# Three load buffers in reordered attention rounds, and slot experts whose column groups take quarters of the first layer

**Profile.** The page is one execution under the profiler, slowest core; times in us unless marked ns, Lnnn a source line. Parts: engine busy times, 40 slices in busy tenths (PEclk is TensorE's granted clock), DMA queues, the critical chain, the costliest instruction groups (busy, mean ns, idle before and its releaser), DMA issues.

```text
span 1131.5 us, 15007 instructions
## 1 busy us (share of the span) xinstructions
PE 1077.7 (95%) x6267; PEld 833.7 (74%) x6267; DVE 507.2 (45%) x891; ACT 334.6 (30%) x741; POOL 145.3 (13%) x156
## 2 busy tenths in 40 slices
PE   6777878999999999999999999999999999999998
PEld 3556544477778877887788778877887788788887
DVE  4667754376345333533353335333533353335331
ACT  3636541241223222322241224122422241223120
POOL 4666611110002000200020002000200020002000
PEclk7688979989999999999999999999999999999999
DMA  8889827940022001200220012002200120000111
GB/s 241 222 255 256 272 91 309 428 154 1 1 75 75 1 1 75 75 1 1 75 75 1 1 75 75 1 1 75 75 1 1 75 75 1 1 1 28 47 45 49
DMA packets 16499, 93.50 MB, mean 83 GB/s; under 512 B 2352, under 2 KB 2736, under 8 KB 12336
## 3 DMA queue, kind: packets, MB, share of 16 engines
q1 hardware_dynamic: 15424, 77.86, 20.3%
q10 hardware_dynamic: 1008, 14.68, 3.6%
HBM read 87.82 MB, written 4.72 MB: 82 GB/s over the span
## 4 chain that ended last, share of the span: by engine, by line
PE 83%; DVE 2%; issue 0%; ACT 0%
PE banks L1289 24%; PE banks L1291 23%; PE banks L1290 23%; PE banks L1251 6%; PE banks L1233 1%; PE banks L1188 1%; PE banks L1166 1%; PE banks L1178 1%; PE banks L1241 0%; PE banks L1242 0%; PE banks L1095 0%; DVE h_lo L931 0%; PE banks L1102 0%; DVE hid_sum L865 0%; PE banks L1119 0%
## 5 line engine op out<-in xcount | busy, mean ns | idle before, releaser
L1289 PE MATMUL banks<-w_hi,h_hi 128*128 128x512 f32 x1152 | 457.1, 397 | 0.0
L1291 PE MATMUL banks<-w_hi,h_lo 128*128 128x512 f32 x1152 | 452.1, 392 | 0.0
L1290 PE MATMUL banks<-w_lo,h_hi 128*128 128x512 f32 x1152 | 450.0, 391 | 0.0
L931 DVE SCALAR_TENSOR_TENSOR h_lo<-banks,h_hi 128x512 fp32r<-128x512 f32 (+1 forms) x320 | 203.9, 638 | 472.9 <-ACT h_hi L665 472.9
L665 ACT ACTIVATE h_hi<-banks 128x512 fp32r<-128x512 f32 (+1 forms) x320 | 177.8, 556 | 608.2 <-PE banks L1251 608.2
L1289 PEld LDWEIGHTS banks<-w_hi,h_hi 128*128 128x128 f32 x1152 | 216.8, 188 | 57.7 <-issue 11.7
L1291 PEld LDWEIGHTS banks<-w_hi,h_lo 128*128 128x128 f32 x1152 | 216.6, 188 | 51.5
L1290 PEld LDWEIGHTS banks<-w_lo,h_hi 128*128 128x128 f32 x1152 | 217.0, 188 | 46.7
L506 POOL TENSOR_TENSOR w_lo<-ring,w_hi 128x512 fp32r<-128x512 f32 x32 | 49.6, 1567 | 764.9 <-ACT w_hi L658 764.5
L1251 PE MATMUL banks<-cT,tst 128*128 128x512 f32 (+1 forms) x320 | 121.2, 381 | 0.7 <-DVE h_lo L931 0.7
L955 DVE SCALAR_TENSOR_TENSOR acc<-banks,prob,acc 128x512 f32<-128x512 f32 x126 | 93.6, 742 | 18.2 <-PE banks L1291 18.2
(11 more groups left out here) (145 smaller groups left out, 585.2 us busy)
## 6 DMA issues: line engine op xcount, KB each, us to landing
ring<-in_wts SPq DMA_DIRECT2D x25, 2048.0 KB, 8.5
ring<-in_wts ACTq DMA_DIRECT2D x7, 2048.0 KB, 12.3
vwin<-in_vwin SPq DMA_DIRECT2D x16, 384.0 KB, 6.9
qk<-in_q SPq DMA_DIRECT2D x16, 288.0 KB, 5.3
qk<-in_k SPq DMA_DIRECT2D x32, 144.0 KB, 6.1
vraw<-in_vpool SPq DMA_DIRECT2D x16, 288.0 KB
out<-acc SPq DMA_DIRECT2D x18, 256.0 KB, 2.0
mask<-in_mask SPq DMA_DIRECT2D x1, 96.0 KB, 3.1
```

What stands on the lines that cost most here:

```text
L931: e.scalar_tensor_tensor(out=h_lo[:, g % 2, f, 0:w], in0=z_bank(g, f)[:, 0:w], scalar=0.0, in1=h_hi[:, g % 2, f, 0:w], op0=ALU.max, op1=AL ...
L1289: e.matmul(b[:, :], h_hi[:, g % 2, f, tile], w2_hi[:, f, :], start=(f == 0), stop=False)
L1290: e.matmul(b[:, :], h_hi[:, g % 2, f, tile], w2_lo[:, f, :], start=False, stop=False)
L1291: got = e.matmul(b[:, :], h_lo[:, g % 2, f, tile], w2_hi[:, f, :], start=False, stop=(f == FT - 1))
```

**Timings so far.**

| | before |
|---|---|
| median of three runs | 1130.41 us |
| profiled execution, its own time | 1133.33 us |
| profiled execution, span | 1131.5 us |
| TensorE busy | 1077.7 us (95%) |
| VectorE busy | 507.2 us (45%) |
| ScalarE busy | 334.6 us (30%) |
| GpSimd busy | 145.3 us (13%) |
| moved by DMA | 93.50 MB |

**Reference program.**

```python
# attention, B, H, S, DH = 4, 8, 576, 64: sm_attn on q, k, v averaged over 4 rows, repeated 4 times,
# plus attention masked to abs(row - column) < 4
x = (out_up + out_local)                      # -> (2304, 512)
# slot experts
logits = x @ phi                              # phi: 512 x 32
d = np.exp(logits - logits.max(0)); d /= d.sum(0) + 1e-09
slot_input = (d.T @ x).reshape(8, 4, 512)
for e in range(8):
    slot_out[e] = np.maximum(slot_input[e] @ w1[e], 0.0) @ w2[e]      # 512 -> 1024 -> 512
c = np.exp(logits - logits.max(1)); c /= c.sum(1) + 1e-09
x = c @ slot_out.reshape(32, 512)
# dense experts, P from 8 rounds of row and column scaling of exp(x @ w_gate)
for e in range(8):
    out += P[:, e:e + 1] * (np.maximum(x @ w1[e], 0.0) @ w2[e])
```

**Change tried.** The buffers of q and k, of vwin and of vraw become three each. The third q and k buffer lies in its own tile. The queue issues the loads of pair r + 3 in round r. The jobs of the slot logits get fixed places in the rounds (five places instead of four) in place of the queue, and GpSimd and VectorE take their work of a round in another order. Six weight units instead of seven are loaded in the rounds, in rounds 4, 7, 10, 12, 14 and 15. The warming matmuls between the last jobs are four of 512 columns in place of two of 128. In the slot experts each column group takes a quarter of the 1024 columns and sums over all input rows; ScalarE copies the result with the maximum, two transposes turn it, and VectorE copies it once. The clearing of hidT goes from GpSimd to ScalarE.

```diff
-NQK, NVW, NVR, NQP, NVP, NSM, NPL, NPT, WARM = 2, 2, 2, 2, 3, 3, 2, 2, 2
+NQK, NVW, NVR, NQP, NVP, NSM, NPL, NPT, WARM = 3, 3, 3, 2, 3, 3, 2, 2, 4
-PLACES = 4
-SOFT, RING = 2 * E, 7
-UNIT_SLOT = [2, 3, 4, 5, 6, 0, 1, 7, 8, 9] + [2, 3, 4, 5, 6, 7] + [u % 2 for u in range(SOFT)]
+PLACES = 5
+SOFT, RING = 2 * E, 6
+LOAD_AT = (4, 7, 10, 12, 14, 15)
+UNIT_SLOT = [2, 3, 4, 5, 0, 1, 6, 7, 8, 9] + [2, 3, 4, 5, 6, 7] + [u % 2 for u in range(SOFT)]
...
+    b0, i = B - 1, PAIRS - 1
+    late = [("x", i, 0), ("max", b0), ("x", i, 1), ("spread", b0), ("slots", b0), ("weights", b0)]
...
     def sync(e):
-        for i in range(1, PAIRS + 1):
-            if i + 1 < PAIRS:
-                load_qk(i + 1)
-                load_vraw(i + 1)
-            if i > 2:
-                load_vwin(i - 1)
+        for r in range(PAIRS):
+            if r + 3 < PAIRS:
+                load_qk(r + 3)
+                load_vraw(r + 3)
+            if 3 <= r + 1 < PAIRS:
+                load_vwin(r + 1)
...
     def gpsimd(e):
         for r in range(PAIRS + 1):
+            if r:
+                normalise_local(r - 1)
             if r + 1 < PAIRS:
                 pool_qk(r + 1)
-            if r:
-                normalise_local(r - 1)
             if r < PAIRS:
                 pool_v(r)
-        on.wait_ge(d_pe, (B - 1, "slots"))
-        on.wait_ge(d_dve, (B - 1, "total"))
-        e.memset(hidT[:, :, :, :], 0.0).then_inc(hid_zero.sem, 1)
...
     def scalar(e):
-            if r % 2 and loads < RING:
+            if r in LOAD_AT:
...
+        e.activation(hidT[:, :, :, :].rearrange("p e f s -> p (e f s)"),
+                     ones[:, 0:1].broadcast_to([P, E * FT * SLOTS]), ACT.Copy, scale=0.0).then_inc(hid_zero.sem, 1)
-            e.activation(hid_p[:, e_ % 2, 0, :], bank[2][:, :], ACT.Copy).then_inc(up_act.sem, 1)
+            e.activation(hid_p[:, e_ % 2, :], bank[2 + e_ % 2][:, 0:FF // 4], ACT.Relu).then_inc(up_copied.sem, 1)
...
     def vector(e):
         for r in range(ROUNDS):
+            if 0 <= r - 1 < PAIRS:
+                sum_both(r - 1)
             if 0 <= r - MIX_LAG:
                 combine(r - MIX_LAG)
...
             if 0 <= r - 1 < PAIRS:
-                normalise(r - 1)
+                turn_local(r - 1)
             job((r, 2))
             job((r, 3))
-            if 0 <= r - 1 < PAIRS:
-                turn_local(r - 1)
+            job((r, 4))
...
-                e.tensor_reduce(
-                    hid_sum[:, e_ % 2, 4 * c:4 * (c + 1), :],
...
-            e.tensor_scalar(hidT[:, e_, :, SLOTS_E * e_:SLOTS_E * (e_ + 1)], hid_sum[:, e_ % 2, :, :], 0.0, None,
-                            ALU.max).then_inc(hid_made.sem, 1)
+            e.tensor_copy(hidT[:, e_, :, mine].rearrange("p (j h) s -> p h j s", h=2),
+                          bank[4 * (e_ % 2)][:, 0:2 * P].rearrange("p (h j s) -> p h j s", h=2, j=4)[
+                              :, :, :, mine]).then_inc(hid_made.sem, 1)
...
     def tensor(e):
         def keep_warm():
             for _ in range(WARM):
-                e.matmul(bank[LOCAL][:, 0:P], ones[:, :], ones[:, :], start=True, stop=True)
+                fill(bank[LOCAL], BANK)
...
         def expert_up(e_):
-            for c in range(2):
-                for kt in range(KT):
-                    got = e.matmul(bank[2 + c][SLOTS * kt:SLOTS * (kt + 1), :], sinT[:, kt, :],
-                                   w[:, kt, BANK * c:BANK * (c + 1)], start=True, stop=True,
-                                   tile_position=(0, SLOTS * kt))
+            for kt in range(KT):
+                for j in range(4):
+                    got = e.matmul(bank[2 + e_ % 2][SLOTS * j:SLOTS * (j + 1), 0:FF // 4], sinT[:, kt, :],
+                                   w[:, kt, FF // 4 * j:FF // 4 * (j + 1)], start=(kt == 0), stop=(kt == KT - 1),
+                                   tile_position=(0, SLOTS * j))
...
         def expert_turn(e_):
-            for c in range(2):
-                for f in range(FT // 2):
-                    got = e.transpose(bank[4 * c][:, P * f:P * (f + 1)], hid_p[:, e_ % 2, c, P * f:P * (f + 1)],
-                                      ident[:, :])
+            for h in range(2):
+                got = e.transpose(bank[4 * (e_ % 2)][:, P * h:P * (h + 1)], hid_p[:, e_ % 2, P * h:P * (h + 1)],
+                                  ident[:, :])
```

More of the change, by code:

```diff
@@ L76, in attention_plan @@
 def attention_plan():
[L79 to L87, removed]
+    agenda = {}
+    for b0 in range(B):
+        i = PPB * b0 + PPB - 1
+        r0 = i + MIX_LAG
+        for r, n, job in ((r0, 1, ("part", b0, 0)), (r0, 2, ("part", b0, 1)), (r0, 3, ("total", b0)),
+                          (r0 + 1, 2, ("max", b0)), (r0 + 2, 0, ("spread", b0)), (r0 + 2, 3, ("slots", b0)),
+                          (r0 + 3, 2, ("weights", b0))):
+            agenda[r, n] = job
+        for late, first, second in ((1, (r0 + 1, 0), (r0 + 1, 1)), (2, (r0 + 3, 0), (r0 + 3, 1)),
+                                    (3, (r0 + 3, 3), (r0 + 3, 4)), (4, (r0 + 4, 0), (r0 + 4, 4))):
+            j = i if late == 1 else i + late - 1
+            if j < PAIRS:
+                agenda[first], agenda[second] = ("x", j, 0), ("x", j, 1)
+    for i in range(PPB - 1):
+        for half in range(2):
+            agenda[i + MIX_LAG, half] = ("x", i, half)
+    places, takers = {}, []
     for r in range(ROUNDS):
@@ L91, in attention_plan @@
             takers.extend([("pooled", r - V_LAG, hd) for hd in range(2)])
[L92 to L103, removed]
+        for n in range(PLACES):
+            if (r, n) in agenda:
+                places[r, n] = agenda[r, n]
+                takers.append(agenda[r, n])
+    b0, i = B - 1, PAIRS - 1
+    late = [("x", i, 0), ("max", b0), ("x", i, 1), ("spread", b0), ("slots", b0), ("weights", b0)]
+    rest = [("rest", n) for n in range(len(late))]
+    places.update(zip(rest, late))
+    takers.extend(late)
     return places, rest, {job: n for n, job in enumerate(takers)}, takers
@@ L152, in program @@
     first = ExitStack()
-    qk = sb(first, "qk", [P, NQK, 3, KAT])
+    qk2 = sb(first, "qk2", [P, 2, 3, KAT])
     first.close()
@@ L160, in program @@
     prob = sb(whole, "prob", [P, TT + 1, E + 1])
-    assert N + KT * P + P + D + (TT + 1) * (E + 1) >= NQK * 3 * KAT
+    assert N + KT * P + P + D + (TT + 1) * (E + 1) >= 2 * 3 * KAT
     ring2 = sb(whole, "ring2", [P, 2, UNIT])
     moe = ExitStack()
-    ring5 = sb(moe, "ring5", [P, 5, UNIT])
+    ring4a = sb(moe, "ring4a", [P, 4, UNIT])
     logit = sb(moe, "logit", [QT, TILES, SLOTS])
@@ L182, in program @@
     ident_b = sb(attn, "ident_b", [P, P], BF16)
+    qk1 = sb(attn, "qk1", [P, 1, 3, KAT])
     vwin = sb(attn, "vwin", [P, NVW, NB, P])
@@ L194, in program @@
     attn.close()
+    qk = [qk2[:, 0, :, :], qk2[:, 1, :, :], qk1[:, 0, :, :]]
     local_stat, pooled_stat = stat[:, :, :, 0:2 * NB], stat[0:SPH, :, :, 2 * NB:]
@@ L203, in program @@
     sinT = sb(mid, "sinT", [P, KT, SLOTS])
-    hid_p = sb(mid, "hid_p", [P, 2, 2, BANK])
+    hid_p = sb(mid, "hid_p", [P, 2, FF // 4])
+    sb(mid, "in_use_by_attention", [P, 3 * BANK + 2 * FT * SLOTS_E])
     hidT = sb(mid, "hidT", [P, E, FT, SLOTS])
-    hid_sum = sb(mid, "hid_sum", [P, 2, FT, SLOTS_E])
-    ring3 = sb(mid, "ring3", [P, 3, UNIT])
+    ring4b = sb(mid, "ring4b", [P, 4, UNIT])
     mid.close()
@@ L223, in program @@
     dense.close()
-    slots = [ring[:, n, :] for ring, count in ((ring2, 2), (ring5, 5), (ring3, 3)) for n in range(count)]
+    slots = [ring[:, n, :] for ring, count in ((ring2, 2), (ring4a, 4), (ring4b, 4)) for n in range(count)]
     sum_rows, sum_cols = small[:, 0:TT], small[:, TT:TT + E]
@@ L260, in program @@
     ones_set = mark("ones", ["busy", "ones"])
-    qk_zero = mark("qk_zero", range(7))
+    qk_zero = mark("qk_zero", [(tile, n) for tile in range(2) for n in range(7)])
     mask_made = mark("mask_made", ["ident", "mask"])
@@ L291, in program @@
     sin_dve = mark("slot_input", ["sum", "rec", "sel", "copied"])
[L292 to L296, removed]
+    up_done = mark("hidden_up", range(E))
+    up_copied = mark("hidden_copied", range(E))
+    hid_turned = mark("hidden_turned", range(E))
     hid_made = mark("hidden_made", range(E))
@@ L387, in load_qk @@
                 on.wait_ge(qk_pooled, i - NQK)
-            e.dma_start(qk[:, n, 0, 0:S], q_d[i, :, :]).then_inc(qk_in[n].sem, 16)
+            e.dma_start(qk[n][:, 0, 0:S], q_d[i, :, :]).then_inc(qk_in[n].sem, 16)
             for hd in range(2):
                 rr = slice(DH * hd, DH * (hd + 1))
-                e.dma_start(qk[rr, n, 1 + hd, EDGE:EDGE + S], k_d[i, rr, :]).then_inc(qk_in[n].sem, 16)
+                e.dma_start(qk[n][rr, 1 + hd, EDGE:EDGE + S], k_d[i, rr, :]).then_inc(qk_in[n].sem, 16)
         def load_vraw(i):
@@ L407, in sync @@
         load_qk(1)
-        for i in range(2):
+        load_vraw(0)
+        load_vwin(0)
+        load_qk(2)
+        for i in range(1, 3):
             load_vraw(i)
```

(79 more changed lines are left out.)

**Predicted.** The prediction took the attention rounds and the slot experts behind them to decide the time, the dense part being untouched. Rounds 11, experts 7, tail 3, less 1 for weight loads, gave 20 us saved: 1110 us, range 1100 to 1121.

**After the run.** The kernel now needs 2.6% less time.

The changed kernel takes 1103.51 us (median of four runs, 1098.62 to 1104.2) against 1130.67 us for the kernel before (one run was added to the three given above; median of four, 1129.38 to 1136.74): a ratio of 0.974, with a 95% interval of 0.9695 to 0.9785.

| stretch | before, us | after, us | difference |
|---|---|---|---|
| start to the end of the last values (attention) | 162.9 | 137.1 | -25.8 |
| to the first matmul of the slot experts | 18.6 | 17.6 | -1.0 |
| to the copy of the slots (the eight experts) | 43.7 | 40.2 | -3.5 |
| to the first second-layer matmul of the dense part | 13.2 | 13.6 | +0.3 |
| to the end | 893.0 | 893.1 | 0.0 |

What follows compares the result with a forecast made beforehand.

Steps and rivals of the forecast that it cites:

- The reason given for the rounds: Attention rounds: third buffers break the loop of pooling, load and landing, and GpSimd normalises before it pools; 11 us.
- the rounds' term: Attention rounds: a round of about 8 us becomes 0.7 us shorter in each of 16 rounds, 11 us in all.
- The floor named for VectorE: Attention rounds: VectorE's own work, about 6.5 us a round, is left beside transfers once the loop is broken.
- The later weight units: Attention rounds: one 2 MB load leaves the rounds, named within their 11 us without a size of its own.
- The experts' mechanism: Slot experts: eight transposes become two, two VectorE steps one; 1.0 us less in each of seven periods, 7 us.
- a floor that was sized too low: Behind the last values: twelve 2 MB units must land instead of eleven, each 4.9 us; 1 us taken off the gain.
- The tail behind the last values: Between last values and slot experts: memset off GpSimd, earlier maximum and warm fills bring about 3 us.

**Why the prediction was right on the time and off in its terms.**

The main cause of the 27 us is the shorter attention round: 9.1 us before, 7.2 us after, and with it 25.8 of the 30.0 us by which the two profiled spans differ (two kernels with the same rounds had 22 to 24). Four parts of the change share it. Undone alone, as ratios to the kernel before run beside them (the changed kernel: 0.974, interval 0.9695 to 0.9785), three of them gave: the order of the work on VectorE 0.992 (0.991 to 0.994), a loss of some 20 us; the third buffers 0.981 (0.976 to 0.987) and the order on GpSimd 0.979 (0.977 to 0.981), both with overlapping intervals, so that neither loss is clear of the noise by itself. The buffers and both orders undone together gave 0.989 (0.984 to 0.994); with the weight units, the fourth part, put back into earlier rounds too, the time was that of the kernel before (0.999, 0.997 to 1.001). That last kernel still had the fixed places, six units, the new experts and the new tail, which together bring nothing that was measured. So the rounds carry nearly the whole gain, and the parts do not add up; that each removes a wait which the others would have shown is a reading of the waits. Whether the fixed places cost something in the rounds that experts and tail gave back was not separated: the last values of that kernel came at 167.0 us, against 162.9 before.

**The reason given for the rounds was a part of the cause.** The prediction said that the third buffers break a loop of pooling, load and landing. The wait they were meant for did shrink: with two buffers GpSimd waited 22.3 us for q and k in the middle of the rounds, with three 5.3. But with three buffers and only GpSimd's old order it waited 22.4 us, at nearly the same time of the kernel. The largest single part was VectorE's order, which the prediction named only as a limit. When VectorE sums at the start of a round, GpSimd normalises while VectorE goes on, and the turn (VectorE's transposing of the probabilities) finds its input: 29.0 us of idle time ahead of the turns became 1.5. When the sums stayed late, GpSimd's wait for them rose from 23.2 to 39.8 us though its wait for the loads was only 1.4.

**The step that failed is the size of the rounds' term.** The prediction took a round as "about 8 us", for which it shows no row, and forecast 0.7 us less in each of 16: 11 us. The round was 9.1 us on average, since two early rounds, from 49 to 73 us, took 12 us each; it became 1.9 us shorter, and the last values came 25.8 us earlier. The floor named for VectorE, about 6.5 us, was sound: it is now busy 70.35 of 80 us, 6.3 us of a round of 7.2.

**The later weight units were counted too low.** The prediction gave a unit that leaves the rounds no own price. Moving six units from rounds 4 to 15 into rounds 1 to 11, with two buffers and the old order, cost 9.1 us (1123.4 to 1132.6 us), and GpSimd's wait for q and k rose from 12.1 to 27.2 us: 2 MB units in flight early delay the loads of the pairs, although the units come from ScalarE's queue and the pairs from another. The Trainium skill, "DMA: Bandwidth & Descriptors", section "Issuing engines are not separate DMA queues", says that DMAs issued from different engines share the same 16 DMA engines and interleave. The trace agrees by these two waits.

**The experts' mechanism was right and their gain was lost to a floor that was sized too low.** Forecast were 7 us, less 1 us for weight loads: the prediction looked at the eleventh unit behind the rounds, due just after the experts and some 55 us behind the last values. The period fell as said, from 5.20 to 4.30 us (the forecast was 1.0 us a period), and twice as many first-layer instructions took 1.73 us against 1.72. But the first layer of the eighth expert waited 3.5 us for its unit and then took 1.7 us more at a lower clock, and the twelfth unit, the second of the dense part, landed only 63.6 us behind the last values. ScalarE waited 0.52 us for it, and from there the chain runs into the dense part, so that by this chain the dense part would have begun no earlier without the wait in the eighth expert. The experts' stretch shrank by 3.5 us, and with the old experts in the changed kernel the time was 1104.2 us, no difference that was measured. With two of the twelve loads behind the rounds left out, the same stretch took 34.75 us instead of 40.2, and the dense part began 64.7 us behind the last values instead of 71.3. The twelve units can start only after the last values, so shorter rounds move loads and experts alike and ease nothing here.

**The tail behind the last values was over-sized.** The prediction gave 3 us to the memset that leaves GpSimd, the earlier maximum and the warming matmuls; measured were 1.0 us, and 0.4 to 2.7 us in the eight other kernels with this tail. VectorE's sel_n did fall from 1.55 to 0.25 us when the memset left GpSimd. The four longer warming matmuls, however, stand in the chain between the last jobs five times, for 0.9 to 1.5 us each, where the shorter ones stood in it twice, for 0.85 and 0.72 us. That they ate the rest was read from the chain alone; no run isolated it.

That the time, 7 us below the forecast of 1110 us, still lay within its range is in part luck: a rounds' term too low by some 15 us stood against experts and tail too high by about 5, and the profiled spans differ by 3 us more than the medians.

**What to carry to other kernels.**

In a pipeline of engines that each work in program order, look first at what stands behind a wait in the same queue: a small step that another engine needs (here the sums) goes ahead of the long ones, and jobs that can wait go behind them. Reorder the engines of a loop together: with the new order on GpSimd and the old one on VectorE the kernel was slower (ratio to the kernel before 0.991 to 0.994) than with the old one on both (0.980 to 0.989). Before shortening a stage, count the bytes that must land in it: behind the rounds the loads ran at 426 GB/s, and 0.9 us less work in each expert changed no time that was measured.

**What the runs showed of the hardware that was not expected.**

A short VectorE operation took as long as the GpSimd memset beside it. Before the change sel_n, 32 elements a partition, took 1.54 us from 178.46 us (1.55 us in the chain), and GpSimd's memset ran from 178.16 us for 1.80 us: they ended within 0.05 us of each other. With the memset on ScalarE, running beside it again, the same operation took 0.24 us. The Trainium skill, "SBUF — State Buffer", section "Who interferes with whom", states that VectorE and GpSimd share a pair of ports under an exclusive lock; these two durations agree with it, though no run varied the memset alone.

After a wait of 3.5 us on TensorE the next 32 matmuls took 3.60 us at a granted clock of 0.53, near the lower of the two levels, instead of 1.91 us. With two loads left out there was no such wait, and the granted clock stayed at 1.00 through the same stretch.

The landing of a fixed set of loads timed the start of the dense part, wherever the rounds ended: in six kernels with the new experts, ScalarE got the last of the twelve 2 MB units 62.9 to 63.6 us behind the last values, while these came from 137.1 to 156.9 us.
